# The vector engine's order of work in the channel and token stages of a mixer kernel

## The chip, the cores and the metric

The kernel runs on one core of a Trainium2 chip. The metric is the device time of one launch in microseconds, the median of three runs: 845.79 us before the change (844.92 to 845.94).

## The reference, cut to what matters

Attention comes first; behind it a mixer, and then a second mixer. The change acts where the first mixer's channel product and the second one's token products are computed.

```python
# attention output, regrouped to x of (4, 448, 768); cos/sin mixing over tokens gives u = x + y
u = u + np.maximum(u @ w_ch, 0.0)                      # channel: 4 x 6 tiles of 128 x 448
xt = u.transpose(0, 2, 1)
h = np.maximum(xt @ w_tok1, 0.0) @ w_tok2              # tokens up (448 -> 256), tokens down (256 -> 448)
u = u + h.transpose(0, 2, 1)
h2 = np.maximum(u @ w_ch1, 0.0) @ w_ch2                # 768 -> 1536 -> 768
out = u + h2
```

## The kernel before

Every fp32 product is done as three products of split operands: ScalarE writes the rounded part (hi), VectorE the remainder (lo = raw - hi), TensorE multiplies hi*hi, hi*lo and lo*hi. The channel product goes tile by tile, n = 0 to 23 (six tiles for each of four batches). VectorE adds each tile to x (`add_channel`) and transposes it (`turn_block`); the transposed tiles go through HBM and come back as rows, which are split (`rows_to_lo`) for the token products. There are eight half batches j; TensorE's order is the channel tiles 0 to 8, and then for each j: tokens up (24 matmuls), one channel tile, tokens down for three tiles, two channel tiles. Where the channel tiles have run out, the first seven products of the last stage (M1, M2, M6, M7, M4, M5, M3, a Strassen scheme over quarter blocks) stand in their places. `tokens_down` of one tile waits until VectorE has added the tile two before it (`u2_made`), and `tokens_up` until `rows_to_lo` of its half is done. All engines run their instructions in program order.

Of the kernel before, what the change touches and what calls it, by code (L numbers as in the profile page):

```python
# [24 lines left out]
BATCH, HEADS, SEQ, HEAD_DIM = 4, 12, 448, 64  # L25
# [5 lines left out]
D_TILES = MODEL // P  # L31
# [9 lines left out]
HALF_D = HALF // P  # L41
# [21 lines left out]
M1, M2, M3, M4, M5, M6, M7 = range(1, 8)  # L63
M_ORDER = (M1, M2, M6, M7, M4, M5, M3)
B11, B21, T2, T3, T4, T1, B22 = range(7)
# [56 lines left out]
def mixer_kernel(nc, kq_t, v, cap, w_theta, w_tok_r_t, w_tok_i_t, w_ch, w_tok1, w_tok2,  # L122
                 w_ch1, w_ch2, out_t, sum_scratch, inverse_scratch, u_scratch, rows_scratch, block_scratch, quad_scratch):
    ctx = ExitStack()
    with ctx:
# [3 lines left out]
        def sem(name):  # L129
            return ctx.enter_context(nc.semaphore(name))  # L130
# [11 lines left out]
        def x_tile(b, d):  # L142
            return x_t[:, b // 2, d, b % 2 * SEQ:(b % 2 + 1) * SEQ]
# [4 lines left out]
        def x_quarter(k, n):  # L148
            return x_t[:, 0, k:D_TILES:2, n * SEQ:(n + 1) * SEQ]
# [246 lines left out]
        block_sums_made = sem("block_sums_made")  # L396
# [367 lines left out]
        def _(act):  # L764
# [82 lines left out]
            def block_to_hi(s, e):  # L847

                if e in (B11, B21, B22):
                    if s == 0:  # L850
                        act.wait_ge(u2_made, D_TILES * (2 if e == B22 else 1))
                        whole = x_quarter(int(e != B11), int(e == B22))
                    else:
                        act.wait_ge(blocks_loaded, 64)
                        whole = block_raw[e][:, :, :]
                else:
                    act.wait_ge(block_sums_made, 4 * s + {T2: 2, T3: 3, T4: 4, T1: 4}[e])
                    whole = block_raw[e][:, :, :]
                if s == 0 and e == B22:
                    for half in range(2):  # L860
                        act.wait_ge(squares_stored[half], 16 * SQUARES * BATCH)
                if s == 0 and e < T2:
                    act.wait_ge(channel_ready, 2 * D_TILES)
                act.activation(block_hi[e][:, :, :], whole, ACT.Copy).then_inc(block_hi_made, 1)
# [111 lines left out]
        def _(dve):  # L976
# [175 lines left out]
            def make_u_lo(b, d):  # L1152
                dve.wait_ge(u_hi_made, D_TILES * b + d + 1)
                dve.tensor_tensor(u_lo[b][:, d, :], x_tile(b, d), u_hi[b][:, d, :].bitcast(F32), ALU.subtract
                                  ).then_inc(u_lo_made, 1)
# [19 lines left out]
            def block_to_lo(s, e):  # L1175

                dve.wait_ge(block_hi_made, N_BLOCKS * s + e + 1)
                whole = block_raw[e][:, :, :]
                if s == 0 and e in (B11, B21, B22):
                    whole = x_quarter(int(e != B11), int(e == B22))  # L1180
                dve.tensor_tensor(block_lo[e][:, :, :], whole, block_hi[e][:, :, :].bitcast(F32), ALU.subtract
                                  ).then_inc(block_lo_made, 1)

            def part_to_lo(q):

                if q < ROUNDS * PARTS:
                    slot = SLOTS[q]
                    dve.wait_ge(part_hi_made, q + 1)
                    dve.tensor_tensor(part_lo[slot][:, :], part_raw[slot][:, :], part_hi[slot][:, :].bitcast(F32),  # L1189
                                      ALU.subtract).then_inc(part_lo_made, 1)  # L1190
# [26 lines left out]
            def relu_to_lo(s, g, m):  # L1217

                tile = h_tile(g, *QUARTER_OF[m])
                dve.wait_ge(relu_hi_made, relu_step(s, g, m))  # L1220
                dve.scalar_tensor_tensor(out=h_lo[tile][:, :], in0=h_raw[tile][:, :], scalar=0.0,
                                         in1=h_hi[tile][:, :].bitcast(F32), op0=ALU.max, op1=ALU.subtract
                                         ).then_inc(relu_lo_made, 1)
# [66 lines left out]
            def add_channel(b, d):  # L1290

                dve.wait_ge(channel_ready, D_TILES * b + d + 1)
                dve.scalar_tensor_tensor(out=x_tile(b, d), in0=psum[:, d % 2, 0:SEQ], scalar=0.0,
                                         in1=x_tile(b, d), op0=ALU.max, op1=ALU.add
                                         ).then_inc(block_made, 1)

            def turn_block(b, d):

                j = 2 * b + d // HALF_D
                after(dve, squares_stored[j % 2], 16 * SQUARES * (j // 2))  # L1300
                dve.wait_ge(block_made, D_TILES * b + d + 1)
                place_of_d = slice(d % HALF_D * SQUARE, (d % HALF_D + 1) * SQUARE)
                dve.transpose(block_turned[j % 2][:, :, place_of_d],
                              x_tile(b, d).rearrange("p (m c) -> p m c", c=SQUARE)).then_inc(squares_turned, 1)

            def rows_to_lo(b, half):
                dve.wait_ge(rows_hi_made, 2 * b + half + 1)
                columns = slice(half * HALF, (half + 1) * HALF)
                dve.tensor_tensor(rows_lo[0:KEYS, :, columns], rows_raw[0:KEYS, :, columns],
                                  rows_hi[0:KEYS, :, columns].bitcast(F32), ALU.subtract  # L1310
                                  ).then_inc(rows_lo_made, 1)

            def hidden_to_lo(b, half):
                part = slice(half * HALF, (half + 1) * HALF)
                for m in range(2):
                    dve.wait_ge(hidden_hi_made, 4 * b + 2 * half + m + 1)
                    dve.scalar_tensor_tensor(out=hidden_lo[:, m, part], in0=psum[:, 4 + m, 0:HALF],
                                             scalar=0.0, in1=hidden_hi[:, m, part].bitcast(F32),
                                             op0=ALU.max, op1=ALU.subtract).then_inc(hidden_lo_made, 1)

            def add_tokens(b, d):
                dve.wait_ge(tok2_ready, D_TILES * b + d + 1)
                dve.tensor_tensor(x_tile(b, d), psum[:, 6 + d % 2, 0:SEQ], x_tile(b, d), ALU.add
                                  ).then_inc(u2_made, 1)

            def add_token_half(j):
                for d in range(HALF_D * (j % 2), HALF_D * (j % 2 + 1)):
                    add_tokens(j // 2, d)

            def channel_step(n):  # L1330
                add_channel(n // D_TILES, n % D_TILES)
                if n == 3 * D_TILES - 1:
                    for k in range(D_TILES):
                        make_u_lo(3, k)
                turn_block(n // D_TILES, n % D_TILES)

            for n in range(HALF_D):
                channel_step(n)
                for k in range(2 * n, 2 * n + 2):
                    make_u_lo(1, k)  # L1340
            for n in range(HALF_D, 7):
                channel_step(n)
            rows_to_lo(0, 0)
            for n in range(7, BATCH * D_TILES - 1):
                j, step = (n - 8) // 3, (n - 8) % 3
                channel_step(n)
                if n >= 8 and step == 0:
                    hidden_to_lo(j // 2, j % 2)
                elif n >= 8 and step == 1:
                    add_token_half(j)  # L1350
                    rows_to_lo((j + 1) // 2, (j + 1) % 2)
                if 9 <= n < 9 + HALF_D:
                    for k in range(2 * (n - 9), 2 * (n - 9) + 2):
                        make_u_lo(2, k)
                if n == 16:
                    block_to_lo(0, B11)
                if n == 19:
                    block_to_lo(0, B21)
                if n == BATCH * D_TILES - 2:
                    part_to_lo(0)  # L1360
            channel_step(BATCH * D_TILES - 1)
            rows_to_lo(3, 0)
            sum_blocks(0, T1)
            part_to_lo(1)
            hidden_to_lo(2, 1)
            sum_blocks(0, T2)
            sum_blocks(0, T3)
            for d in range(3, 5):
                add_tokens(2, d)
            sum_blocks(0, T4)  # L1370
            add_tokens(2, 5)
            block_to_lo(0, T2)
            part_to_lo(2)
            block_to_lo(0, T3)
# [7 lines left out]
            part_to_lo(4)  # L1382
            block_to_lo(0, T1)
            part_to_lo(5)
            block_to_lo(0, B22)
            hidden_to_lo(3, 1)
            add_product(0, 0, M4)
            part_to_lo(6)
            add_product(0, 0, M5)
            add_tokens(3, 3)  # L1390
            part_to_lo(7)
            for d in range(4, 6):
                add_tokens(3, d)
            part_to_lo(8)
            relu_to_lo(0, 0, M2)
            relu_to_lo(0, 0, M4)

            def rise(s, g, steps):
                for m in steps:
# [360 lines left out]
```

## Time and profile before

| | before |
|---|---|
| median of the runs | 845.79 us |
| profiled execution's own time | 845.94 us |
| its span | 844.1 us |
| TensorE matmul busy | 830.6 us (98%) |
| VectorE busy | 580.2 us (69%) |
| ScalarE busy | 385.8 us (46%) |
| DMA, mean over the span | 120 GB/s |
| share of TensorE in the chain that ended last | 83% |

The profile is of one execution on the chip. Busy time is the time in which an engine had an instruction under way; a VectorE instruction's printed length can reach a little into the next one's start. Lines such as L1309 are lines of the kernel before.

### The profile page before, as it was taken

The numbers are of one execution on the slowest core, as the hardware profiler recorded it, in microseconds if no ns is written. First come the engines' busy times: TensorE is split into PE (matmuls) and PEld (weight loads), VectorE is DVE, ScalarE is ACT, GpSimd is POOL, SyncE is SP. The second block draws the span as 40 slices with busy tenths as digits, with TensorE's granted clock in tenths as the row PEclk, the third lists the DMA queues.
The fourth block names the chain that finished last, engine by engine and source line by source line (L and its number), as shares of the span: only waits on it lengthen the run. The fifth ranks groups of instructions, "written<-read, shape, count | busy, mean of one in ns | idle before, by whom it ended". The sixth has DMA issues, their size and how long they took to land.

```text
span 844.1 us, 12707 instructions
## 1 busy us (share of the span) xinstructions
PE 830.6 (98%) x4960; PEld 718.5 (85%) x4960; DVE 580.2 (69%) x905; ACT 385.8 (46%) x531; POOL 116.1 (14%) x79
## 2 busy tenths in 40 slices
PE   8999999999999999999999999999999999999997
PEld 6555555588899999999999999999999999999997
DVE  5899999989957785965547589777536178771311
ACT  6999999846454443712222125444242134441110
POOL 0253546322000000034332000000000000000000
PEclk9999999999999999999999999999999999999999
DMA  6547675244211221327664542633523164532131
GB/s 164 168 126 193 168 183 143 59 118 121 78 50 52 63 68 39 113 82 205 196 193 125 161 122 95 197 111 107 194 56 118 53 200 146 172 100 56 55 105 66
DMA packets 90380, 101.71 MB, mean 120 GB/s; under 512 B 37680, under 2 KB 88016, under 8 KB 90320
## 3 DMA queue, kind: packets, MB, share of 16 engines
q1 hardware_dynamic: 90096, 100.67, 42.0%
q8 instruction: 40, 0.66, 0.3%
q10 hardware_dynamic: 224, 0.23, 0.1%
q14 instruction: 20, 0.16, 0.1%
HBM read 76.62 MB, written 24.24 MB: 119 GB/s over the span
## 4 chain that ended last, share of the span: by engine, by line
PE 83%; DVE 11%; issue 4%; ACT 1%; DMA 1%; POOL 0%; DVEq 0%; POOLq 0%; ACTq 0%
PE psum L1433 24%; PE psum L1435 24%; PE psum L1434 24%; PE psum L1474 5%; PE psum L1445 3%; DVE tile_sums L998 2%; PE psum L1448 1%; PE psum L1501 1%; DVE tile_sums L1005 1%; DMA sum_scratch<-sum_rows 1%; DVE kq_hi L983 1%; DVE kq_lo L985 1%; DVE sum_rows L1020 1%; DVE x_t L1011 1%; DVE cos_z L1100 1%
## 5 line engine op out<-in xcount | busy, mean ns | idle before, releaser
L1189 DVE TENSOR_TENSOR part_lo<-part_raw,part_hi 128x384 fp32r<-128x384 f32 x132 | 72.3, 552 | 82.5 <-ACT part_hi L870 82.5
L870 ACT ACTIVATE part_hi<-part_raw 128x384 fp32r<-128x384 f32 x132 | 64.6, 516 | 125.4 <-DMA part_raw<-moe_w_ch 115.3
L1433 PE MATMUL psum<-h_hi,part_hi 128*128 128x448 f32 x288 | 104.5, 363 | 0.0
L1435 PE MATMUL psum<-h_hi,part_lo 128*128 128x448 f32 x288 | 104.4, 362 | 0.0
L1434 PE MATMUL psum<-h_lo,part_hi 128*128 128x448 f32 x288 | 103.7, 360 | 0.0
L1433 PE MATMUL psum<-block_hi,part_hi 128*128 128x448 f32 x252 | 91.5, 363 | 0.0
L1435 PE MATMUL psum<-block_hi,part_lo 128*128 128x448 f32 x252 | 91.3, 362 | 0.0
L1434 PE MATMUL psum<-block_lo,part_hi 128*128 128x448 f32 x252 | 90.7, 360 | 0.0
L1474 PE MATMUL psum<-ring,values 128*32 128x448 f32 x768 | 81.4, 542 | 0.6 <-issue 0.6
L779 ACT ACTIVATE ring<-psum,score_scale 128x1344 f32<-128x1344 f32 (+1 forms) x48 | 75.3, 1569 | 9.8 <-PE psum L1448 6.9
L782 ACT ACTIVATE ring<-ring,cap_col 128x1344 f32<-128x1344 f32 (+1 forms) x48 | 77.2, 1608 | 1.6
L1474 PEld LDWEIGHTS psum<-ring,values 128*32 128x32 f32 x768 | 22.7, 109 | 43.2 <-issue 43.0
L1435 PEld LDWEIGHTS psum<-h_hi,part_lo 128*128 128x128 f32 x288 | 54.1, 188 | 4.3
L1434 PEld LDWEIGHTS psum<-h_lo,part_hi 128*128 128x128 f32 x288 | 53.9, 187 | 3.7
L1433 PE MATMUL psum<-token_hi,z_hi 128*128 128x448 f32 x144 | 53.3, 370 | 3.7 <-DVE z_lo L1135 3.7
L1433 PE MATMUL psum<-theta_hi,x_hi 128*128 128x384 f32 x168 | 56.6, 337 | 0.0
L1433 PEld LDWEIGHTS psum<-h_hi,part_hi 128*128 128x128 f32 x288 | 54.1, 188 | 2.8
L1435 PE MATMUL psum<-theta_hi,x_lo 128*128 128x384 f32 x168 | 56.2, 334 | 0.0
L1434 PE MATMUL psum<-theta_lo,x_hi 128*128 128x384 f32 x168 | 56.2, 334 | 0.0
L885 ACT ACTIVATE h_hi<-h_raw 128x448 fp32r<-128x448 f32 x48 | 27.6, 575 | 59.1 <-DVE h_raw L1201 31.1
L1435 PE MATMUL psum<-token_hi,z_lo 128*128 128x448 f32 x144 | 53.1, 369 | 0.0
L1434 PE MATMUL psum<-token_lo,z_hi 128*128 128x448 f32 x144 | 53.0, 368 | 0.0
(151 smaller groups left out, 2022.4 us busy)
## 6 DMA issues: line engine op xcount, KB each, us to landing
part_raw<-moe_w_ch SPq DMA_DIRECT2D x84, 192.0 KB, 2.4
kq_raw<-kq_t SPq DMA_DIRECT2D x47, 224.0 KB, 3.7
part_raw<-quad_scratch SPq DMA_DIRECT2D x48, 192.0 KB, 2.3
values<-v SPq DMA_DIRECT2D x48, 112.0 KB, 3.3
inverse_rows<-inverse_scratch SPq DMA_DIRECT2D x12, 448.0 KB, 6.3
rows_scratch<-turned SPq DMA_DIRECT2D x112, 48.0 KB, 1.7
x_rows<-rows_scratch SPq DMA_DIRECT2D x28, 192.0 KB, 2.4
block_scratch<-block_turned SPq DMA_DIRECT2D x32, 168.0 KB, 3.1
```

The lines of the kernel that those rows point to most:

```text
L779: act.activation(places, psum[:, first:end, 0:SEQ], ACT.Tanh, scale=score_scale[:, :]).then_inc(tanh_done, 1)
L782: act.activation(places, places, ACT.Exp, scale=cap_col[:, :]).then_inc(probs_ready, 1)
L870: act.activation(part_hi[SLOTS[q]][:, :], part_raw[SLOTS[q]][:, :], ACT.Copy).then_inc(part_hi_made, 1)
L885: act.activation(h_hi[tile][:, :], h_raw[tile][:, :], ACT.Relu).then_inc(relu_hi_made, 1)
L983: dve.tensor_copy(kq_hi[s][:, :], raw).then_inc(kq_hi_made, 1)
L998: dve.tensor_tensor(total, tiles_of_both(pair, A0, B0), tiles_of_both(pair, A1, B1), ALU.add).then_inc(tiles_added, 1)
L1189: dve.tensor_tensor(part_lo[slot][:, :], part_raw[slot][:, :], part_hi[slot][:, :].bitcast(F32), ALU.subtract).then_inc(part_lo_made, 1)
L1433: pe.matmul(out, left[0], right[0], start=start, stop=False)
L1434: pe.matmul(out, left[0], right[1], start=False, stop=False)
L1435: return pe.matmul(out, left[1], right[0], start=False, stop=stop)
L1445: b_mm = pe.matmul(psum[:, b_tile, 0:SEQ], left[s][b_rows, b_keys], right[s][b_rows, queries], start=step == 0, stop=step == 2 and b_tile ...
L1474: mm = pe.matmul(psum[rows, VALUES_BANK, 0:SEQ], own[:, block, 32 * h:32 * h + 32], ring[:, ring_place(pair, tile), :], start=n == 0, stop ...
```

## The change

On VectorE, the remainder of the rows (`rows_to_lo`) for half j is issued just ahead of the addition of channel tile 8 + 3j, where it was issued two additions earlier (one for j = 0). The remainders of batch 2 of u are issued with tiles 6 to 8, and not with 9 to 11. Behind the last channel tile, the three token additions of half 5 stand together behind the fourth block sum; those of half 7 stand behind the additions of M4 and M5, the remainders of parts 7 and 8 and of two relu tiles. On ScalarE, the rounding of block sums waits for all four of them. No instruction is added or removed.

```diff
--- before.py
+++ after.py
@@ -854,7 +854,7 @@
                         act.wait_ge(blocks_loaded, 64)
                         whole = block_raw[e][:, :, :]
                 else:
-                    act.wait_ge(block_sums_made, 4 * s + {T2: 2, T3: 3, T4: 4, T1: 4}[e])
+                    act.wait_ge(block_sums_made, 4 * (s + 1))
                     whole = block_raw[e][:, :, :]
                 if s == 0 and e == B22:
                     for half in range(2):
@@ -1327,48 +1327,37 @@
                 for d in range(HALF_D * (j % 2), HALF_D * (j % 2 + 1)):
                     add_tokens(j // 2, d)
 
-            def channel_step(n):
-                add_channel(n // D_TILES, n % D_TILES)
+            for n in range(BATCH * D_TILES):
+                b, d = n // D_TILES, n % D_TILES
+                j, step = (n - 8) // 3, (n - 8) % 3
+                if n >= 8 and step == 0:
+                    rows_to_lo(j // 2, j % 2)
+                add_channel(b, d)
                 if n == 3 * D_TILES - 1:
                     for k in range(D_TILES):
                         make_u_lo(3, k)
-                turn_block(n // D_TILES, n % D_TILES)
-
-            for n in range(HALF_D):
-                channel_step(n)
-                for k in range(2 * n, 2 * n + 2):
-                    make_u_lo(1, k)
-            for n in range(HALF_D, 7):
-                channel_step(n)
-            rows_to_lo(0, 0)
-            for n in range(7, BATCH * D_TILES - 1):
-                j, step = (n - 8) // 3, (n - 8) % 3
-                channel_step(n)
-                if n >= 8 and step == 0:
+                turn_block(b, d)
+                if n < HALF_D or D_TILES <= n < D_TILES + HALF_D:
+                    for k in range(2 * d, 2 * d + 2):
+                        make_u_lo(b + 1, k)
+                if 8 <= n < BATCH * D_TILES - 1 and step == 0:
                     hidden_to_lo(j // 2, j % 2)
-                elif n >= 8 and step == 1:
+                if n >= 8 and step == 1:
                     add_token_half(j)
-                    rows_to_lo((j + 1) // 2, (j + 1) % 2)
-                if 9 <= n < 9 + HALF_D:
-                    for k in range(2 * (n - 9), 2 * (n - 9) + 2):
-                        make_u_lo(2, k)
                 if n == 16:
                     block_to_lo(0, B11)
                 if n == 19:
                     block_to_lo(0, B21)
                 if n == BATCH * D_TILES - 2:
                     part_to_lo(0)
-            channel_step(BATCH * D_TILES - 1)
             rows_to_lo(3, 0)
             sum_blocks(0, T1)
             part_to_lo(1)
             hidden_to_lo(2, 1)
             sum_blocks(0, T2)
             sum_blocks(0, T3)
-            for d in range(3, 5):
-                add_tokens(2, d)
             sum_blocks(0, T4)
-            add_tokens(2, 5)
+            add_token_half(5)
             block_to_lo(0, T2)
             part_to_lo(2)
             block_to_lo(0, T3)
@@ -1382,18 +1371,16 @@
             part_to_lo(4)
             block_to_lo(0, T1)
             part_to_lo(5)
+            hidden_to_lo(3, 1)
+            relu_to_lo(0, 0, M2)
             block_to_lo(0, B22)
-            hidden_to_lo(3, 1)
+            part_to_lo(6)
+            part_to_lo(7)
             add_product(0, 0, M4)
-            part_to_lo(6)
+            part_to_lo(8)
             add_product(0, 0, M5)
-            add_tokens(3, 3)
-            part_to_lo(7)
-            for d in range(4, 6):
-                add_tokens(3, d)
-            part_to_lo(8)
-            relu_to_lo(0, 0, M2)
             relu_to_lo(0, 0, M4)
+            add_token_half(7)
 
             def rise(s, g, steps):
                 for m in steps:
```

## Rows read from the trace of the kernel before

**Rows 1.** The page's first part: busy time of TensorE and of its weight loads.
```profile
PE 830.6 (98%) x4960; PEld 718.5 (85%) x4960; DVE 580.2 (69%) x905; ACT 385.8 (46%) x531; POOL 116.1 (14%) x79
```
**Rows 2.** Timeline, VectorE and TensorE around tokens up: start, length (us), instruction.
```profile
393.41 1.72 DVE L1309 TENSOR_TENSOR rows_lo<-rows_raw,rows_hi 112x1536 fp32r<-112x1536 f32 x1
...
396.44 0.65 DVE L1303 STREAM_TRANSPOSE block_turned<-x_t 128x448 f32<-128x448 f32 x1
...
452.74 1.51 DVE L1181 TENSOR_TENSOR block_lo<-x_t,block_hi 128x1344 fp32r<-128x1344 f32 x1
...
399.11 0.34 PE L1433 MATMUL psum<-rows_hi,tok_hi 112*128 112x384 f32 x1
```
**Rows 3.** Timeline, VectorE behind the last channel tile.
```profile
502.43 0.62 DVE L1323 TENSOR_TENSOR x_t<-psum,x_t 128x448 f32<-128x448 f32 x1 [0.57 <-PE psum L1435]
502.97 1.55 DVE L1173 TENSOR_TENSOR block_raw<-block_raw,x_t 128x1344 f32<-128x1344 f32 x1
...
524.26 0.62 DVE L1323 TENSOR_TENSOR x_t<-psum,x_t 128x448 f32<-128x448 f32 x1
...
525.46 0.62 DVE L1323 TENSOR_TENSOR x_t<-psum,x_t 128x448 f32<-128x448 f32 x1
```

## The prediction, made before the change was run

> TensorE bounds the kernel: it is busy for 98% of the span [rows 1], and between 380 and 640 us, where the change acts, the waits show none of its. The change adds and removes no work, so it can gain nothing there; it can only make TensorE wait for VectorE. The sum is that of the new waits.
>
> Tokens up of half 0 starts at 399.11. Now, behind the transpose that starts at 396.44 (VectorE is free near 397.0), stand two remainders of u (about 0.55 each, estimated from their size against the others) and the rows' remainder of 1.72: done near 399.9, a wait of 0.8 [rows 2]. In halves 1 and 2 only the rows' remainder follows the transpose; it ends some 0.35 before the product starts: none. In halves 3 and 4 a block remainder of 1.51 stands between them [rows 2]: 1.51 - 0.35, so 1.1 each. In half 5 it is one part remainder of 0.5: 0.2. Together 3.2.
>
> Behind the last channel tile, token addition 3 of half 5 comes behind the fourth block sum of 1.55. The product that needs its bank could start near 502.2, when the one before ends (the addition at 502.43); the addition now ends near 503.1 [rows 3]: 0.9. In half 7 the addition that starts at 524.26 slips behind two part remainders and two relu remainders, about 2.1 together, and ends near 526.9, while the last product of tokens down could start near 525.2 [rows 3]: 1.7. All of it lies on TensorE's chain, which has no slack later on: 3.2 + 0.9 + 1.7 = 5.8, so 845.8 + 5.8, about 851.6 us. ScalarE's later rounding of the block sums is covered, since its first user is behind a tokens up of 4.1 us.
>
> The strongest way to the other side: the lengths in the trace reach into each other and TensorE's queue hides most of these short lags, so that it waits for under 1.5 us in all and the time stays at about 846.5.
>
> I predict 851.6 us, with a range of 848.8 to 854.0. Chances: faster by over 0.2% 0.01, within 0.2% 0.07, slower by over 0.2% 0.92.

## The result and the profile after

The changed kernel took 855.78 us (median of four, 853.22 to 857.47) against 845.36 for the kernel before (843.96 to 845.94): a ratio of 1.0124, 95% interval 1.0094 to 1.0152, so 10.4 us slower. The profiled execution of the changed kernel took 852.75 us, the shortest of its executions, with a span of 850.9 us.

Lines of the page of the changed kernel (span; busy times as in [rows 1]; the shares of the chain that ended last, by line):
```profile
span 850.9 us, 12707 instructions
PE 827.8 (97%) x4960; PEld 712.7 (84%) x4960; DVE 583.1 (69%) x905; ACT 385.5 (45%) x531; POOL 116.8 (14%) x79
PE psum L1422 23%; PE psum L1420 23%; PE psum L1421 23%; PE psum L1461 7%; PE psum L1432 5%; PE psum L1488 2%; DVE rows_lo L1309 1%; DVE block_lo L1181 1%; ACT ring L779 1%; DVE tile_sums L998 1%; DVE cos_z L1100 1%; DVE reduced L1096 1%; PE psum L1435 1%; ACT ring L782 1%; DVE block_raw L1173 1%
```
TensorE is busy for 2.8 us less in a span that is 6.8 us longer: the added time is time in which it stands still. (The trace of before has three stretches ahead of the changed stage, from 13, 201 and 228 us on, in which the granted clock was 0.50 of full speed and products took longer; this trace has none.) The remainders of rows and blocks on VectorE (`rows_lo`, `block_lo`) are in the chain now, 1% each; the chain of before named neither. The waits of TensorE in the changed kernel (total us, times, longest us) say for whom:
```profile
PE psum L1420 <- DVE rows_lo L1309: 5.8, 3, 2.3
PE psum L1420 <- DVE x_t L1323: 2.0, 2, 1.5
PE psum L1420 <- issue: 0.2, 1, 0.2
```
None of these three stood in the list of before. They come at six places. This is the timeline of TensorE in the changed kernel, the first product behind each wait:
```profile
399.10 0.41 PE L1420 MATMUL psum<-rows_hi,tok_hi 112*128 112x384 f32 x1 [2.29 <-DVE rows_lo L1309]
...
457.42 0.41 PE L1420 MATMUL psum<-rows_hi,tok_hi 112*128 112x384 f32 x1 [2.33 <-DVE rows_lo L1309]
...
477.39 0.41 PE L1420 MATMUL psum<-rows_hi,tok_hi 112*128 112x384 f32 x1 [1.18 <-DVE rows_lo L1309]
...
496.37 0.42 PE L1420 MATMUL psum<-rows_hi,tok_hi 112*128 112x384 f32 x1 [0.18 <-issue]
...
507.20 0.44 PE L1420 MATMUL psum<-tok_hi,hidden_hi 128*128 128x448 f32 x1 [0.40 <-DVE x_t L1323]
...
531.97 0.44 PE L1420 MATMUL psum<-tok_hi,hidden_hi 128*128 128x448 f32 x1 [1.55 <-DVE x_t L1323]
```
The first four are the first products of tokens up in halves 0, 3, 4 and 5, the last two are the first products of the last tile of tokens down in halves 5 and 7. The products of 448 columns before them follow each other every 0.20 us; a printed wait is about 0.17 short of what is lost, since the product before it is drawn with its full length. Start to start, the six lost 2.47, 2.51, 1.34, 0.34, 0.57 and 1.72 us beyond the usual 0.20. That is 8.95 together. The product behind each of them came 0.05 to 0.1 late as well. TensorE's program is the same in both kernels, so its products can be set side by side: counted from the first channel product, the changed kernel's fall behind at these six places only, by 9.3 us in all.

The ends agree with it. From the first product of the channel tiles (364.23 us in the changed kernel, 366.71 before) to the end of the span there were 486.7 us, and 477.4 before: 9.3 us more. What came ahead of the changed stage was 2.5 us shorter in this one execution. The change does not touch that part; the trace of before has the lower clock there, as said above, and the changed kernel's has not.

### The profile page after: what moved, and what is told of

It is laid out like the page before. It is cut to its first block, busy times and chain, and to the rows that moved or that the text cites. A ratio compares the mean times of both kernels' runs of the same rounds, so it can differ in the third digit from the quotient of the medians.

```text
span 850.9 us, 12707 instructions
## 1 busy us (share of the span) xinstructions
PE 827.8 (97%) x4960; PEld 712.7 (84%) x4960; DVE 583.1 (69%) x905; ACT 385.5 (45%) x531; POOL 116.8 (14%) x79
## 4 chain that ended last, share of the span: by engine, by line
PE 83%; DVE 11%; issue 3%; ACT 2%; DMA 1%; DVEq 0%; ACTq 0%
PE psum L1422 23%; PE psum L1420 23%; PE psum L1421 23%; PE psum L1461 7%; PE psum L1432 5%; PE psum L1488 2%; DVE rows_lo L1309 1%; DVE block_lo L1181 1%; ACT ring L779 1%; DVE tile_sums L998 1%; DVE cos_z L1100 1%; DVE reduced L1096 1%; PE psum L1435 1%; ACT ring L782 1%; DVE block_raw L1173 1%
## 5 line engine op out<-in xcount | busy, mean ns | idle before, releaser
L1421 PE MATMUL psum<-u_lo,channel_hi 128*128 128x448 f32 x144 | 52.2, 363 | 0.0
```

Source lines behind the costliest of these rows:

```text
L1421: pe.matmul(out, left[0], right[1], start=False, stop=False)
```

## Why two of the waits are so long: what the two traces show

The timeline of VectorE in the changed kernel, ahead of tokens up in halves 0 and 3:
```profile
393.96 0.65 DVE L1303 STREAM_TRANSPOSE block_turned<-x_t 128x448 f32<-128x448 f32 x1
394.53 1.94 DVE L1154 TENSOR_TENSOR u_lo<-x_t,u_hi 128x448 fp32r<-128x448 f32 x2
396.40 2.55 DVE L1309 TENSOR_TENSOR rows_lo<-rows_raw,rows_hi 112x1536 fp32r<-112x1536 f32 x1
...
453.17 1.52 DVE L1181 TENSOR_TENSOR block_lo<-x_t,block_hi 128x1344 fp32r<-128x1344 f32 x1
454.60 2.56 DVE L1309 TENSOR_TENSOR rows_lo<-rows_raw,rows_hi 112x1536 fp32r<-112x1536 f32 x1
```
The rows' remainder took 2.55 and 2.56 us where it took 1.72 before [rows 2], and the two remainders of u 1.94 where other pairs took 1.12. GpSimd's timeline in the same stretches of the changed kernel:
```profile
394.61 1.38 POOL L755 TENSOR_TENSOR quads<-quads 128x384 f32<-128x384 f32 x1
396.07 1.26 POOL L757 TENSOR_TENSOR quads<-quads 128x384 f32<-128x384 f32 x1
...
453.49 2.06 POOL L751 TENSOR_TENSOR quads<-quads 128x384 f32<-128x384 f32 x1 [12.40 <-DMA quads<-moe_w_ch]
```
GpSimd adds and subtracts weights for the last stage there (`sum_quads`), in bursts that follow their own transfers. Its sum that starts at 396.07 ends at 397.33, 0.93 after VectorE took up the remainder at 396.40; 0.93 + 1.72 is 2.65, and it took 2.55. At 454.60 the same sum is 0.95 + 1.72 = 2.67, and it took 2.56. So VectorE seems to wait for GpSimd's instruction to end, and then to run at its usual pace (0.1 us less than the sum each time). The Trainium skill, "SBUF — State Buffer", section "Who interferes with whom", states that a VectorE instruction with two SBUF inputs contends with a GpSimd instruction that reads SBUF, and that the one that starts first blocks the other; these rows agree.

The longer duration could be read before the change was made. In the kernel before, VectorE's remainder of half 1
```profile
411.23 2.37 DVE L1309 TENSOR_TENSOR rows_lo<-rows_raw,rows_hi 112x1536 fp32r<-112x1536 f32 x1
```
began while GpSimd was in this one:
```profile
410.97 1.02 POOL L755 TENSOR_TENSOR quads<-quads 128x384 f32<-128x384 f32 x1
```
It took 2.37 us in place of 1.72, and nobody waited for it, since tokens up of half 1 was 4 us away.

## Experiments

**1. The loop's part alone.** The channel loop of the changed kernel, with the order behind the last channel tile and ScalarE's waits of the kernel before.
```diff
+                if n >= 8 and step == 0:
+                    rows_to_lo(j // 2, j % 2)
+                add_channel(b, d)
...
+                if n < HALF_D or D_TILES <= n < D_TILES + HALF_D:
+                    for k in range(2 * d, 2 * d + 2):
+                        make_u_lo(b + 1, k)
...
-                    rows_to_lo((j + 1) // 2, (j + 1) % 2)
-                if 9 <= n < 9 + HALF_D:
-                    for k in range(2 * (n - 9), 2 * (n - 9) + 2):
-                        make_u_lo(2, k)
```


> Only the placement inside the channel loop is the changed one (rows' remainders just ahead of tiles 8 + 3j, remainders of u batch 2 with tiles 6 to 8); the order behind the last channel tile and the waits of ScalarE are those of before. Theory A (the late rows' remainders stop TensorE, and the tail is the smaller part): the four waits at tokens up of halves 0, 3, 4 and 5 are all there, start to start 2.5, 2.5, 1.3 and 0.4 us over the usual 0.2, so this takes 6.5 to 8 us more than before. Rival B (the order behind the last channel tile is the greater part of the loss, also in what it shifts later on): under 4 us more than before.

Measured: 852.32 us against 844.18 of before on the same chip, ratio 1.0108 (1.0084 to 1.0133), 8.1 us more. Its waits:
```profile
PE psum L1424 <- DVE rows_lo L1309: 6.1, 3, 2.6
```
No wait for a token addition is left. From the first channel product to the end it took 7.2 us more than before, all of it at the four waits at tokens up. Theory A holds, with 0.1 us more than it expected; rival B falls. Of the four executions three took 851.9 to 852.5 us, with a mean granted clock of 0.997 or 0.998; the fourth took 855.96, with 0.992.

**2. The tail's part alone.** The channel loop of before, the rest as changed.
```diff
-                    act.wait_ge(block_sums_made, 4 * s + {T2: 2, T3: 3, T4: 4, T1: 4}[e])
+                    act.wait_ge(block_sums_made, 4 * (s + 1))
...
-            for d in range(3, 5):
-                add_tokens(2, d)
             sum_blocks(0, T4)
-            add_tokens(2, 5)
+            add_token_half(5)
```
(and the order of the additions and remainders around M4 and M5, as in the change)

> The channel loop is that of before; only the order behind the last channel tile and ScalarE's wait for all four block sums are the changed ones. Theory A: only the two waits for a token addition (halves 5 and 7) are left, 0.6 and 1.8 us start to start, so 2 to 3 us more than before, and none at tokens up. Rival B: over 6 us more than before.

Measured: 848.25 us against 844.18, ratio 1.0044 (1.0028 to 1.0059), 4.1 us more.
```profile
PE psum L1429 <- DVE x_t L1323: 2.4, 2, 1.6
```
The two waits are those expected, and none is at tokens up, but the one in half 5 was 0.82 here and 0.40 in the changed kernel. Both together lost 2.9 us in the trace. The median lies 1.2 us above that and above the 2 to 3 expected, with an interval of 2.4 to 5.0 us; what made up the difference was not seen (one of the two longest executions, 849.16 us, had a mean granted clock of 0.993, but the other, 849.11, had 0.998). The two halves do not add up to the whole (8.1 + 4.1 = 12.2 against 10.4); 0.4 of that is the shorter wait in half 5, where the late rows' remainder already held TensorE back.

**3. GpSimd nearly still, in the changed kernel.** The 24 sums over the quads work on 8 columns of 384; the other values keep what was loaded, so most of the last stage's sums of weights are left out.
```diff
-                a11, a12, a21, a22 = [quads[:, e, :] for e in range(4)]
+                a11, a12, a21, a22 = [quads[:, e, 0:8] for e in range(4)]
```


> The changed kernel with GpSimd's 24 sums over the quads cut to 8 columns each (the rest of their values is left out; transfers and semaphores stay). Theory C (in the changed kernel the rows' remainder of halves 0 and 3 takes 2.55 in place of 1.72 us, and other VectorE work near it is longer too, because GpSimd reads SBUF at the same time): with GpSimd nearly still the remainders take 1.72 again, the wait at tokens up 0 falls from 2.3 to about 0.7 us and that of half 3 from 2.3 to about 1.1, the others stay; in all about 3 us less than the changed kernel, 6 to 7.5 more than its own control. Rival D (VectorE was slowed by the transfers or by its own queue, not by GpSimd): the two remainders still take about 2.5 us and nothing is gained.

Measured: 851.32 us against 844.18, ratio 1.0082 (1.0067 to 1.0097), 7.1 us more than before and 6.2 more than its control below. The rows' remainders in this kernel (duration in ns, min/median/max), and TensorE's waits for them:
```profile
L1309 DVE TENSOR_TENSOR rows_lo<-rows_raw,rows_hi x8: 1715/1748/1760, 395.5 to 512.3; 112x1536 fp32r<-112x1536 f32 x8
```
```profile
PE psum L1420 <- DVE rows_lo L1309: 3.4, 3, 1.5
```
The longest remainder is 1.76 us now. The wait at tokens up 0 fell from 2.29 to 0.66, that in half 3 from 2.33 to 1.53, that in half 4 stayed at 1.18. Theory C holds and rival D falls: it was GpSimd that stretched VectorE's work, and it cost 2.4 us of waiting. Against before the time fell by more, from 10.4 us to 7.1; by the mean granted clock, 0.996 to 0.998 in these four executions and 0.994 in three of the changed kernel's four, part of that may be the clock, which is not shown. The wait in half 3 stayed 0.4 longer than expected. Here, as in the changed kernel, the transpose of tile 16 began 0.46 us after the addition before it had ended, where the other transposes of the loop began within 0.11; this accounts for 0.36, and what held it was not found.

**4. The control for it.** The same edit in the kernel before.

> The control: the kernel before with GpSimd's sums over the quads cut to 8 columns each. In the kernel before, what GpSimd stretches on VectorE (one rows' remainder of 2.37 us) lies in slack, so theory C expects the time of before within 1 us; rival E (the sums on GpSimd cost both kernels the same) expects it about 3 us faster.

Measured: 845.15 us against 844.18, ratio 1.0012 (1.0002 to 1.0021): 1.0 us more, at the edge of what theory C expected, and not 3 us less as rival E did. In the kernel before, GpSimd's sums cost nothing that shows in the time. Ahead of the changed stage the waits did move: those for `z_lo` fell from 3.7 us to 1.2, and one of 2.6 for `x_lo` appeared, but the run with the tail's part alone, whose GpSimd sums are whole, has one of 2.3 there too.

**5. Late, but with nothing in between.** The changed kernel; the rows' remainders stay where it has them, and what stood between them and the transpose is moved behind.
```diff
-                if n < HALF_D or D_TILES <= n < D_TILES + HALF_D:
+                if n < HALF_D:
                     for k in range(2 * d, 2 * d + 2):
                         make_u_lo(b + 1, k)
...
-                if n == 16:
+                if 9 <= n < 9 + HALF_D:
+                    for k in range(2 * (n - 9), 2 * (n - 9) + 2):
+                        make_u_lo(2, k)
+                if n == 17:
                     block_to_lo(0, B11)
-                if n == 19:
+                if n == 20:
                     block_to_lo(0, B21)
```
(and `part_to_lo(0)` between the rows' remainder of half 5 and the last channel addition)

> The changed kernel, with the rows' remainders as late as it has them, but with nothing between the transpose of tile 7 + 3j and the remainder: the remainders of u batch 2 are back with tiles 9 to 11, the two block remainders stand one tile later behind the hidden remainders, the first part's remainder behind the rows' remainder of half 5. Theory F (the late place costs nothing by itself; TensorE waits only for what stands between, lengthened by GpSimd): the waits of 2.3, 2.3, 1.2 and 0.2 us at tokens up 0, 3, 4 and 5 fall to zero, or to at most 0.8 each in 0 and 3 where GpSimd may still lengthen the remainder itself; what is left is the tail's 2 waits, so 3 to 5.5 us above before. Rival G (the late place itself is what costs): waits at every tokens up stay, and the time is over 8 us above before.

Measured: 849.58 us against 845.07, ratio 1.0047 (1.003 to 1.0064), 4.5 us more. TensorE's waits in it, and where the one at tokens up lies:
```profile
PE psum L1423 <- DVE rows_lo L1309: 0.8, 1, 0.8
PE psum L1423 <- DVE x_t L1323: 3.1, 3, 1.6
```
```profile
417.17 0.42 PE L1423 MATMUL psum<-rows_hi,tok_hi 112*128 112x384 f32 x1 [0.78 <-DVE rows_lo L1309]
```
At tokens up 0, 4 and 5 TensorE waits no more, and at 3 it lost 0.2 us. The rows' remainder of half 0 took 1.95 us here: it began at 395.48, 0.32 before the end of a GpSimd sum, and 0.32 + 1.72 is 2.04. The one wait left, 0.78, is in half 1, where the late remainder now has the two remainders of u in front of it again. The late block remainder brought a wait of 0.66 for a token addition in half 3, and the tail's two (0.82 and 1.63) stayed. Theory F holds, rival G falls: of the 10.8 us that the changed kernel lost on this chip (experiment 6), 6.3 go away without a single rows' remainder being issued earlier. The traces say of what kind they are: from the first channel product to the end this one took 5.7 us more than before, the changed kernel's first one 9.3, so 3.6 of the 6.3 are waits. The other 2.7 would fit what the clock cost the changed kernel in experiment 6 (3.2), but no run separates them.

**6. The changed kernel again**, on the chip of experiment 5.

> The changed kernel once more, unaltered, on the chip that runs the one above, so that the two stand side by side. Its new waits sum to 9.2 us start to start in the first trace, while its median was 10.4 us above before. Theory H (the difference of 1 us is the spread between executions): 9 to 10.5 us above before, and the same seven waits within 0.5 us each. Rival I (the changed kernel loses time outside the changed stage as well): waits elsewhere in this trace that the kernel before has not, of over 1 us together.

Measured: 855.92 us against 845.07, ratio 1.0123 (1.0104 to 1.0141), 10.8 us more. The waits are those of the first trace again: 5.8 us in three for the rows' remainders, 2.0 in two for token additions. But its profiled execution took 857.34 us, 4.6 more than the first one. TensorE's timeline behind the wait at tokens up 0:
```profile
397.83 0.37 PE L1422 MATMUL psum<-u_hi,channel_lo 128*128 128x448 f32 x1
400.49 0.57 PE L1420 MATMUL psum<-rows_hi,tok_hi 112*128 112x384 f32 x1 [2.30 <-DVE rows_lo L1309]
400.87 0.52 PE L1421 MATMUL psum<-rows_lo,tok_hi 112*128 112x384 f32 x1
401.19 0.52 PE L1422 MATMUL psum<-rows_hi,tok_lo 112*128 112x384 f32 x1
...
403.75 0.46 PE L1421 MATMUL psum<-rows_lo,tok_hi 112*128 112x384 f32 x1
404.04 0.34 PE L1422 MATMUL psum<-rows_hi,tok_lo 112*128 112x384 f32 x1
404.22 0.34 PE L1420 MATMUL psum<-rows_hi,tok_hi 112*128 112x384 f32 x1
```
and the stretches around it (length; busy time and count of TensorE, its weight loads, VectorE, ScalarE, GpSimd; then the granted clock as a share of full speed; then DMA):
```profile
398.00:400.00 2.00, 0.20 (x1) 0.00 (x0) 2.00 (x1) 0.00 (x0) 0.73 (x1) 1.00 1.00 332
400.00:402.00 2.00, 1.51 (x5) 1.54 (x6) 1.90 (x4) 1.22 (x1) 0.00 (x0) 0.65 0.96 356
402.00:404.00 2.00, 2.00 (x8) 2.00 (x7) 0.68 (x2) 0.26 (x1) 0.00 (x0) 0.50 0.21 25
404.00:406.00 2.00, 2.00 (x13) 2.00 (x13) 0.56 (x1) 0.49 (x1) 0.00 (x0) 1.00 0.65 186
```
In the first trace these products of 384 columns follow each other every 0.17 us from the start. Here they came every 0.32, for some 11 products, and the granted clock was 0.65 and then 0.50 of full speed, the level of 1.2 GHz, until it was back at 1.00 from 404 us on. Ahead of the stop TensorE had been busy without a gap at 1.00. The same came again behind the wait in half 3 (0.51 from 462 to 464 us). Set side by side, product by product, this execution fell behind the first one by 1.6 us at each of the two places and nowhere else: 3.2 us were lost by the clock, 12.4 against 9.3 in all from the first channel product to the end. The other 1.4 of the 4.6 us lie ahead of the first channel product. Neither theory H nor I had it: the 3.2 us are no mere scatter, and they do not lie outside the changed stage either; they come right behind the two longest stops. They do not come each time: in the first trace of this kernel, and in that of experiment 1 with its stops of 2.6 and 2.3 us, the clock stayed at 1.00 there. Nor does it take a stop this long: in the trace of before the clock fell around a stop of 1.1 us that ended at 201.0 us and behind one of 1.8 that ended at 226.7.

## Why the prediction was wrong: the waits were the right ones, two of them were sized too small, and the clock behind them was left out

**The bound, and the direction.** The prediction said that TensorE never waits where the change acts, so that the change can only add waits, and that these are all on its chain. That held. The changed kernel is 10.4 us slower (855.78 us), and from the first channel product to the end its trace is 9.3 us longer than before, all of it at the six places where TensorE now waits for VectorE.

**The places.** Six waits of TensorE were forecast, where VectorE now finishes too late for the next product, and six were found at these places; halves 1 and 2, forecast as free, were free. Sizes, us lost start to start in the changed kernel's first trace:

| where TensorE waits | forecast | measured | with GpSimd nearly still |
|---|---|---|---|
| tokens up, half 0 | 0.8 | 2.47 | 0.83 |
| tokens up, half 3 | 1.1 | 2.51 | 1.70 |
| tokens up, half 4 | 1.1 | 1.34 | 1.34 |
| tokens up, half 5 | 0.2 | 0.34 | 0.34 |
| tokens down, half 5 | 0.9 | 0.57 | 0.58 |
| tokens down, half 7 | 1.7 | 1.72 | 1.72 |
| sum | 5.8 | 8.95 | 6.5 |

**The step that failed: the price of the rows' remainder and of what stands ahead of it.** The sum took 1.72 us for every rows' remainder and 0.55 for a remainder of u. Where they now stand, in halves 0 and 3, GpSimd is at work on sums that read SBUF: the remainder took 2.55 us in both, and the pair of u remainders 1.94 in place of 1.12. With GpSimd's sums cut to 8 of 384 columns no rows' remainder took over 1.76 us, the wait in half 0 fell to what was forecast, and 2.4 us of waiting went away. The kernel before showed that price already, a remainder of 2.37 us that began under a GpSimd sum; it had been read past, since nobody waited for that one.

Two smaller terms were off as well. The slack, the time between the end of a rows' remainder right behind the transpose and the first product of tokens up, was put at 0.35. In half 4 the block remainder moved the rows' remainder back by 1.44 us (473.95 to 475.39 in the changed kernel) and 1.34 were lost; in half 5 the part's remainder moved it by 0.44 and 0.34 were lost: the slack there was 0.1. In half 0 with GpSimd nearly still the two u remainders moved it by 1.04 and 0.83 were lost: 0.2. In half 3 a late transpose added 0.36. And the sum added the waits up as if each stood alone: tokens down in half 5, forecast at 0.9, lost 0.99 with the tail's part of the change alone, but 0.57 in the changed kernel, where the late rows' remainder had already held TensorE back. The 1.7 forecast for half 7 was met (1.72).

**What was left out: the clock.** The sum held waits only. In a second trace of the changed kernel TensorE stood still for 2.3 us at the same two places, and its products of 384 columns then came every 0.32 us in place of 0.17 (granted clock 0.50 of full speed, the 1.2 GHz level) for some 11 products in a row. That cost 1.6 us each time, 3.2 in that execution, which took 857.34 us; the first trace had the same waits with the clock at 1.00 throughout and took 852.75. The median lies between the two. Where the clock fell in the executions that were not profiled was not seen, but the mean granted clock of each is on record. At 1.000 the changed kernel took 852.75, and two executions of the kernel before, on another chip, took 843.40 and 843.80: 9.0 to 9.4 us apart, about the waits alone. At 0.997 the changed kernel took 853.22 and 854.00, and at 0.993 to 0.996 it took 855.31 to 857.47 (six executions); the kernel before, at 0.993 to 0.998, took 843.87 to 846.64. So the clock would account for the 1 us that the median (10.4) has above the waits (9.3); for the executions without a trace that is not shown.

**The main cause.** TensorE waits for the remainder that VectorE makes just before tokens up, since the change puts other work between the transpose and that remainder, one channel tile (3.6 us) before it is needed. With the channel loop's part of the change alone the kernel was 8.1 us slower; with the part behind the last channel tile alone, 4.1. With the remainders left late but nothing between them and the transpose, the changed kernel was only 4.5 us slower than before and not 10.8 on the same chip, with waits at tokens up down from 5.8 us to 0.8. So the late place is not what costs: a slack of 0.1 to 0.2 us is left in it, and the u remainders, the block remainders of 1.5 us and the part's remainder each took more than that.

**The other side.** The strongest way to no change was that TensorE's queue would hide short lags. It hid none: even the wait in half 5, forecast at 0.2, was lost in full, as 0.34. ScalarE's later rounding of the block sums was forecast to be covered, and no wait of TensorE for it appeared.

What stays open: about 1 us between the median and the trace with the tail's part alone (4.1 against 2.9); what held the transpose of tile 16 back ahead of half 3, by 0.46 us in place of 0.10, with GpSimd at work or not; and when a stop of TensorE is followed by the lower clock and when it is not.

## What to carry to other kernels

When one engine has no idle time, ask of every moved instruction of a helper engine how long before its first use it now ends, and count everything that stands between its input and it; here a slack of one tile (3.6 us) was gone after one more instruction. Take the price of the moved instruction from the stretch into which it moves and not from the one that it leaves: look at what GpSimd does there, and use the longest duration of the instruction in the trace, not the usual one. A wait of 2.3 us on TensorE cost 1.6 us more where its clock fell behind it, and nothing more where it did not, so one profiled execution without the fall is the lower end, not the middle. Look at the mean granted clock of every execution before taking one for the typical one.

## What the runs showed of the hardware

VectorE's subtraction of two SBUF operands (112 partitions of 1536) took 1.72 us alone and 1.95 to 2.56 when it began under a GpSimd sum, the added time being what was left of GpSimd's instruction (0.32 to 0.95), to within 0.11. It goes the other way as well: the GpSimd sum that takes 1.01 to 1.28 us took up to 2.40 in the changed kernel's first trace and 3.48 once in the kernel before, next to VectorE's remainders. With 8 columns, 0.20 us alone, one took 3.38 (it ended at 458.49) beside six remainders of u that VectorE made in a row (they ended at 458.42). And a stop of TensorE of 2.3 us was followed by its lower clock (0.50 of full speed) in one trace, at 1.6 us each time, and in another was not; in the kernel before, the clock fell around stops of 1.1 and 1.8 us.
